# Windowed attention by whole tiles: one run of twelve transposes per tile, and another order of the first loads

**Trace summary.** How to read it: one execution, slowest core, us unless ns; L and a number is a source line. 1 busy time by engine, 2 the same in 40 slices (tenths; PEclk the granted TensorE clock), 3 DMA queues, 4 the chain that set the end, 5 groups by cost and what they waited for, 6 DMA issues and landing times.

```text
span 504.2 us, 11505 instructions
## 1 busy us (share of the span) xinstructions
PE 492.6 (98%) x4029; PEld 434.3 (86%) x4029; DVE 351.6 (70%) x1041; ACT 215.9 (43%) x580; POOL 221.4 (44%) x292
## 2 busy tenths in 40 slices
PE   6999999999999999999999999999999999999995
PEld 4777777988998999989999899998899998999984
DVE  4999998536633788745888448884478864588843
ACT  6999998646524222333222342223422233322232
POOL 4989998843321233324333343333423332433333
PEclk8999999999999999999999999999999999999999
DMA  8477774930001200021000210002010002100021
GB/s 281 142 219 229 254 242 164 334 128 0 1 1 45 81 1 1 1 63 63 0 0 0 63 63 0 0 0 63 0 62 0 0 0 63 64 1 1 0 64 66
DMA packets 19692, 34.79 MB, mean 69 GB/s; under 512 B 2736, under 2 KB 4272, under 8 KB 19648
## 3 DMA queue, kind: packets, MB, share of 16 engines
q1 hardware_dynamic: 18304, 33.51, 20.3%
q10 hardware_dynamic: 832, 0.62, 0.4%
q0 software_dynamic: 512, 0.08, 0.1%
HBM read 25.47 MB, written 8.74 MB: 68 GB/s over the span
## 4 chain that ended last, share of the span: by engine, by line
PE 96%; DMA 1%; DVE 1%; issue 1%; POOL 0%; ACTq 0%; ACT 0%; DVEq 0%
PE bank L1103 14%; PE bank L1105 13%; PE bank L1104 13%; PE bank L1205 13%; PE bank L1206 13%; PE bank L1204 13%; PE both L1158 6%; PE bank L1134 6%; PE bank L1123 4%; DMA k_sb<-in_k 1%; POOL probs L444 0%; DVE both L983 0%; ACTq L311 0%; PE both L1235 0%; DVE probs L776 0%
## 5 line engine op out<-in xcount | busy, mean ns | idle before, releaser
L497 POOL TENSOR_TENSOR g_hl<-g_tmp,g_hl 128x384 fp32r<-128x384 f32 x96 | 118.8, 1238 | 260.3 <-ACT g_hl L642 246.4
L636 ACT ACTIVATE g_tmp<-g_tmp 128x384 f32<-128x384 f32 x96 | 50.3, 524 | 209.9 <-DVE g_tmp L921 209.9
L1103 PE MATMUL bank<-xt_h,win_h 128*128 128x384 f32 x384 | 130.0, 339 | 0.4 <-issue 0.4
L1105 PE MATMUL bank<-xt_h,win_l 128*128 128x384 f32 x384 | 129.5, 337 | 0.0
L1104 PE MATMUL bank<-xt_l,win_h 128*128 128x384 f32 x384 | 128.9, 336 | 0.0
L1206 PE MATMUL bank<-wout_h,g_hl 128*128 128x512 f32 x288 | 113.6, 395 | 0.0
L1205 PE MATMUL bank<-wout_l,g_hl 128*128 128x512 f32 x288 | 113.5, 394 | 0.0
L1204 PE MATMUL bank<-wout_h,g_hl 128*128 128x512 f32 x288 | 112.6, 391 | 0.0
L921 DVE TENSOR_SCALAR g_tmp<-bank 128x384 f32<-128x384 f32 x96 | 53.0, 552 | 72.1 <-PE bank L1105 71.2
L832 DVE CUSTOM_DVE_ANT_0 both<-x_rows_sb,gates 128x512 f32<-128x512 f32 x90 | 96.7, 1116 | 0.0
L926 DVE TENSOR_TENSOR g_tmp<-bank,g_tmp 128x384 f32<-128x384 f32 x96 | 53.5, 558 | 50.7 <-ACT g_tmp L636 50.7
(11 more groups left out here) (83 smaller groups left out, 449.2 us busy)
## 6 DMA issues: line engine op xcount, KB each, us to landing
v_sb<-in_v SPq DMA_DIRECT2D x18, 256.0 KB, 3.0
q_sb<-in_q SPq DMA_DIRECT2D x17, 256.0 KB, 3.8
k_sb<-in_k SPq DMA_DIRECT2D x16, 256.0 KB, 4.2
x_rows<-x_rows_sb SPq DMA_DIRECT2D x5, 769.5 KB, 5.3
out<-x_rows_sb SPq DMA_DIRECT2D x5, 768.0 KB, 3.6
gates<-in_gs_rows SPq DMA_DIRECT2D x3, 768.0 KB, 4.2
win_raw<-in_w_in SPq DMA_DIRECT2D x8, 256.0 KB, 4.4
wout_raw<-in_w_out SPq DMA_DIRECT2D x8, 256.0 KB, 3.5
```

The source lines that it names most:

```text
L497: nc.gpsimd.tensor_tensor(g_hl[:, f % 4, 1, :], g_tmp[:, f % 2, :], g_hl[:, f % 4, 0, :].bitcast(F32), ALU.subtract).then_inc(s["g_lo"], 1)
L1103: pe.matmul(dst, ah, bh, start=(i == 0), stop=False)
L1105: last = pe.matmul(dst, al, bh, start=False, stop=end)
```

**Starting point.**

| | us |
|---|---|
| median of 3 runs | 508.24 (506.79 to 508.68) |
| profiled execution, its own time | 505.85 |
| span of that execution | 504.2 |
| busy: TensorE matmul (PE) | 492.6 |
| busy: TensorE weight load (PEld) | 434.3 |
| busy: VectorE (DVE) | 351.6 |
| busy: ScalarE (ACT) | 215.9 |
| busy: GpSimd (POOL) | 221.4 |

**Computes.**

```python
scores = np.matmul(q, k.transpose(0, 1, 3, 2)) / np.sqrt(D)
scores = np.where((rel >= 0) & (rel < 128), scores + bias, -1e9)
attn = np.exp(scores - scores.max(-1)); attn /= attn.sum(-1) + 1e-9
x = rows_of(np.matmul(attn, v))                     # 2304 x 512
h = x @ w_in                                        # 512 x 2048
x = np.where(h >= 1, h, np.where(h <= -1, 0, (h + 1) ** 2 / 4)) @ w_out
...
```

**Change tried.** In the attention a step of the pipeline is now a tile instead of a group. TensorE issues in step t the scores of both halves of tile t, the values of both halves of tile t-2, and the twelve transposes of tile t-1. The transposes fill three banks of 512 columns (four blocks each) instead of two of 384 per group; the third bank is one of the two into which the scores of even groups go, so the next tile's scores wait until it has been copied out (`pt_rest`). ScalarE copies the first bank, VectorE the second, and the third is copied by ScalarE for even tiles and by VectorE for odd ones, at the start of the step after. The product of a tile is copied out once instead of twice. At the beginning, ScalarE's queue loads the keys of tiles 0, 1 and 2 whole, the first bias row goes to the other queue, VectorE instead of ScalarE doubles the first bias rows, `ones` is set ahead of other constants, and the first group's denominators are made in two halves of two heads.

```diff
 NG = 2 * NT
-T_BACK, PV_BACK, MIX_BACK = 3, 4, 5
+T_BACK, V_BACK = 1, 2
+REST = 2
...
+        SCORES, TURN, MIXED = (bank[2:4], bank[0:2]), (bank[4], bank[5], bank[3]), bank[6:8]
 
         TURNED = bank[5:8]
...
-            return i - lag if 0 <= i - lag < NG else None
+            return i - lag if 0 <= i - lag < NT else None
+
+        def turned_bank(u, i, eng):
+
+            if i < REST:
+                after(eng, s["pv_done"], QUADS * (2 * u - 1 + i))
+            else:
+                after(eng, s["pv_done"], QUADS * 2 * u)
+            return probsT[:, DM * i:DM * i + DM], TURN[i][:, :]
...
             load_queries(sp, 0, 0, PAIRS, "qk_first")
-            load_queries(sp, 0, PAIRS, KD, "qk_in0")
+            sp.dma_start(bias_start[:, 0, 0, :], base_d[:, 0, :]).then_inc(s["base_first"], 16)
+            load_queries(sp, 0, PAIRS, KD, "q_second")
             sp.dma_start(bias_late[:, 0, 0, :], base_d[:, 2, :]).then_inc(s["base_rest"], 16)
             load_queries(sp, 1, 0, KD, "qk_in1")
             sp.dma_start(cst[:, 0:P], cst_d[:, 0:P]).then_inc(s["cst_in"], 16)
-            load_tile(2)
+            load_queries(sp, 2, 0, KD, "qk_in2")
...
-                pool.wait_ge(s["den_step"], 2 * g + 2)
                 for h in range(HG):
+                    if g == 0 and h == 0:
+                        pool.wait_ge(s["den_first"], 2)
+                    elif h == (PAIRS if g == 0 else 0):
+                        pool.wait_ge(s["den_step"], 2 * g + 2)
                     p = probs_of(g, h)
                     nc.gpsimd.tensor_scalar(p, p, rden[:, g % PZ, h:h + 1], 1.0, ALU.mult, ALU.mult).then_inc(s["scaled"], 1)
...
-            def turned_out(g):
-
-                act.wait_ge(s["pt_done"], 2 * g + 1)
-
-                after(act, s["pv_done"], QUADS * (g - 1))
-                nc.scalar.activation(probsT[:, g % 2, 0], TURN[0][:, 0:KB * P], ACT.Copy).then_inc(s["pt_act"], 1)
+            def turned_first(u):
+
+                act.wait_ge(s["pt_done"], (REST + 1) * u + 1)
+                out, turned = turned_bank(u, 0, act)
+                nc.scalar.activation(out, turned, ACT.Copy).then_inc(s["pt_first"], 1)
+
+            def turned_rest(u):
+
+                act.wait_ge(s["pt_done"], (REST + 1) * (u + 1))
+                out, turned = turned_bank(u, REST, act)
+                nc.scalar.activation(out, turned, ACT.Copy).then_inc(s["pt_rest"], 1)
 
             def attention(i):
 
-                g, turned = stage(i, 0), stage(i, T_BACK)
-                for h in range(HG):
-                    if g is not None:
-                        exps(g, h)
-                    if h == 0 and turned is not None:
-                        turned_out(turned)
+                t, turned, rest = stage(i, 0), stage(i, T_BACK), stage(i, T_BACK + 1)
+                if rest is not None and rest % 2 == 0:
+                    turned_rest(rest)
+                for half in range(2):
+                    for h in range(HG):
+                        if t is not None:
+                            exps(2 * t + half, h)
+                        if half == 1 and h == 0 and turned is not None:
+                            turned_first(turned)
...
@@ -659,23 +683,17 @@
                     split_upper(c + 1, 0)
                     split_upper(c + 1, 1)
 
-            load_keys(act, 0, 0, PAIRS, "qk_first")
-            act.dma_start(bias_start[:, 0, 0, :], base_d[:, 0, :]).then_inc(s["base_first"], 16)
-            load_keys(act, 0, PAIRS, KD, "qk_in0")
-            load_keys(act, 1, 0, KD, "qk_in1")
-            act.wait_ge(s["base_first"], 16)
-            for n in range(2):
-                h = DOUBLES[n]
-                after(act, s["bias_act"], n)
-                nc.scalar.activation(bias(0, h, 2 * h), bias(0, 0, h), ACT.Copy, scale=2.0 ** -h).then_inc(s["bias_act"], 1)
-            for i in range(NG):
-                if i == NG - 12:
+            for t in range(3):
+                load_keys(act, t, 0, KD, f"qk_in{t}" if t else "qk_first")
+            for i in range(NT):
+                if i == NT - 6:
                     act.wait_ge(s["list_written"], 16)
                 attention(i)
+            turned_rest(NT - 2)
             for f in range(BEGUN):
                 square(0, f)
-                if f < T_BACK:
-                    turned_out(NG - T_BACK + f)
+                if f == 1:
+                    turned_first(NT - 1)
...
@@ -778,42 +800,57 @@
                     scale=-0.125, scalar=3.0e38, op0=ALU.add, op1=ALU.min,
                     accum_out=nmax[:, g % PZ, h:h + 1]).then_inc(s["shifted"], 1)
 
+            def first_denominators():
+
+                dve.wait_ge(s["eps_set"], 1)
+                dve.wait_ge(s["exp_done"], PAIRS)
+                link("den_first", 1, nc.vector.tensor_reduce(rsum[:, 0, 0:PAIRS], sums[:, 0, 0:PAIRS, :], AX, ALU.add))
+                nc.vector.reciprocal(rden[:, 0, 0:PAIRS], rsum[:, 0, 0:PAIRS]).then_inc(s["den_first"], 1)
+
             def denominators(g):
 
-                z = g % PZ
-                if g == 0:
-                    dve.wait_ge(s["eps_set"], 1)
+                z, lo = g % PZ, PAIRS if g == 0 else 0
                 dve.wait_ge(s["exp_done"], HG * (g + 1))
                 after(dve, s["scaled"], HG * (g - PZ + 1))
-                link("den_step", 2 * g + 1, nc.vector.tensor_reduce(rsum[:, z, :], sums[:, z, :, :], AX, ALU.add))
-                nc.vector.reciprocal(rden[:, z, :], rsum[:, z, :]).then_inc(s["den_step"], 1)
-
-            def turned_out(g):
-
-                dve.wait_ge(s["pt_done"], 2 * g + 2)
-
-                after(dve, s["pv_done"], QUADS * (g - 1))
-                nc.vector.tensor_copy(probsT[:, g % 2, 1], TURN[1][:, 0:KB * P]).then_inc(s["pt_dve"], 1)
-
-            def mixed_out(g):
-
-                t, half = g // 2, g % 2
-                dve.wait_ge(s["pv_done"], QUADS * (g + 1))
-                nc.vector.tensor_copy(xt_all[:, t, PAIRS * half:PAIRS * half + PAIRS, :],
-                                      both[:, :].rearrange("p (m n) -> p m n", m=2)[:, :, 0:P]).then_inc(s["xt_copied"], 1)
+                link("den_step", 2 * g + 1, nc.vector.tensor_reduce(rsum[:, z, lo:HG], sums[:, z, lo:HG, :], AX, ALU.add))
+                nc.vector.reciprocal(rden[:, z, lo:HG], rsum[:, z, lo:HG]).then_inc(s["den_step"], 1)
+
+            def turned_second(u):
+
+                dve.wait_ge(s["pt_done"], (REST + 1) * u + 2)
+                out, turned = turned_bank(u, 1, dve)
+                nc.vector.tensor_copy(out, turned).then_inc(s["pt_second"], 1)
+
+            def turned_rest(u):
+
+                dve.wait_ge(s["pt_done"], (REST + 1) * (u + 1))
+                out, turned = turned_bank(u, REST, dve)
+                nc.vector.tensor_copy(out, turned).then_inc(s["pt_rest"], 1)
+
+            def mixed_out(t):
+
+                dve.wait_ge(s["pv_done"], QUADS * 2 * (t + 1))
+                nc.vector.tensor_copy(xt_all[:, t, :, :].rearrange("p (z m) n -> p m z n", z=2),
+                                      both[:, :].rearrange("p (m z n) -> p m z n", m=2, n=P)[:, :, 0:2, :]).then_inc(s["xt_copied"], 2)
 
             def attention(i):
 
-                g, done, turned, mixed = (stage(i, lag) for lag in (0, 1, T_BACK, MIX_BACK))
+                t, before, mixed, turned, rest = (stage(i, lag) for lag in (0, 1, V_BACK, T_BACK, T_BACK + 1))
+                if rest is not None and rest % 2 == 1:
+                    turned_rest(rest)
+                for h in range(HG):
+                    if h == PAIRS and before is not None:
+                        denominators(2 * before + 1)
+                    shift(2 * t, h)
+                for h in range(HG):
+                    shift(2 * t + 1, h)
+                    if t == 0 and h == 0:
+                        first_denominators()
                 if mixed is not None:
                     mixed_out(mixed)
-                if g is not None:
-                    for h in range(HG):
-                        shift(g, h)
-                if done is not None:
-                    denominators(done)
+                denominators(2 * t)
                 if turned is not None:
-                    turned_out(turned)
+                    turned_second(turned)
 
             def split_lower(c, half):
...
+                if i == SEAM:
                     dve.wait_ge(s["cst_rest"], 16)
                     nc.vector.tensor_copy(upper[:, :], cst[:, P:2 * P]).then_inc(s["const_done"], 1)
                 attention(i)
-            mixed_out(NG - MIX_BACK)
             denominators(NG - 1)
             for f in range(BEGUN):
                 clip(0, f)
-                if f < T_BACK:
-                    turned_out(NG - T_BACK + f)
-                    greater(0, f)
-                mixed_out(NG - PV_BACK + f)
-            greater(0, BEGUN - 1)
+                greater(0, f)
+                if f == 0:
+                    mixed_out(NT - 2)
+                if f == 1:
```

(136 more changed lines are left out.)

**Forecast.** The prediction took a closed loop over TensorE, VectorE and ScalarE to bound the attention: 5.65 us a tile against 4.58, on 16 tiles, +17 us; start +1 and end -1; 508.2 + 17 = 525 us, range 513 to 531.

**Effect.** New time over old: 1.0512, so slower.

| | before | changed |
|---|---|---|
| median of 6 runs, us | 507.93 (506.28 to 509.49) | 533.36 (531.64 to 536.63) |
| ratio to before | | 1.0512 [1.0486, 1.0539] |
| profiled execution, its own time / span, us | 505.85 / 504.2 | 536.63 / 535.0 |

The change makes the kernel 5.1% slower. The profiled execution is the longest of its six, so its spans show a few us more than the median does.

A forecast was written before the change was run, and what follows sets the result against it.

The forecast's parts named there:

- this loop: Attention: next tile's scores wait for the third bank's copy, which ScalarE makes after all exponentials; 5.8 us a pass.
- The size of the loop: Attention: a tile takes 5.65 us against 4.58, on 16 tiles, which adds 17 us.
- scores of a half, hand-over, first shift and maximum: Attention loop, TensorE to VectorE to ScalarE: scores 0.65 us; shift of 0.35 and maximum, with hand-overs about 0.5 in all.
- eight exponentials and the first copy: Attention loop on ScalarE: eight exponentials 3.6 us, then the first bank's 128x512 copy, about 0.55 us.
- the third copy and its hand-over: Attention loop on ScalarE: the third bank's 128x512 copy, about 0.55 us, before the next scores.
- The tile copied by VectorE: Attention: eight shifts at 0.28 us, reciprocals and three 512-column copies take about the same as 5.8 us, a little less.
- The start and the end: Start: keys 2 to 3 us sooner, but transposes need both halves scaled and scores their copy, +1 us; end: -1 us.
- The other side: Attention: early copies keep the loop within TensorE's tile; saved turns and earlier start give 502 us; faster had chance 0.09.

**Why the forecast had the direction and the cause right and the size too small.**

**The main cause.** The kernel became slower because one of the three banks into which a tile's twelve transposes go is also a bank for the scores of even groups. The scores of the next tile must wait until it has been copied out, and the copy stands in its engine's program behind all work on the tile before. That closes a loop over TensorE, VectorE and ScalarE, 6.3 us long at full clock, where TensorE's work for a tile takes 4.6. With the bank no longer shared (part of the scores left out), and the wait gone, the kernel took 511.1 us instead of 533.4; with the wait alone put back, 534.9. The forecast named this loop, and that step is shown.

Why the bank needs a wait at all: the Trainium skill (PSUM — Partial Sum Buffer, "PSUM bank collisions raise a hardware error") says that two engines may not touch the same bank in the same 32 partitions at once, even at different columns. It follows that spare columns of another bank could not take the last four transposes without a wait either; no run here shows it, since in every kernel measured waits keep the engines apart at a bank.

**The size of the loop: the step that failed.** The forecast was 525 us, at most 531, from a tile of 5.65 us in place of 4.58, 1.07 us times 16 tiles, or 17 us. With the waits filled by idle products, and so at full clock, a tile took 6.27 us; in the kernel before it took 4.77, its few short waits included. 1.5 us times 15 tiles is 22.5 us. Of the 8.4 us that the forecast fell short by, this term has 5.5, and the clock, which was not counted, isn't needed to pass 531: the two executions of the changed kernel at a granted clock of 0.999 took 531.6 and 532.0 us. The terms, 5.85 us in sum (5.8 in the forecast) against 6.33, at a tile whose third bank ScalarE copies (from the start of tile 15's scores at 103.02 us to that of tile 16's at 109.35):

| step | forecast | measured |
|---|---|---|
| scores of a half, hand-over, first shift and maximum | 0.65 + 0.5 = 1.15 | 104.59 - 103.02 = 1.57 |
| eight exponentials and the first copy | 4.15 | 108.72 - 104.59 = 4.13 |
| the third copy and its hand-over | 0.55 | 109.35 - 108.72 = 0.63 |

The two rows of ScalarE, which works without a stop there, came out right to about 0.1 us. What was too small is the passage from TensorE to VectorE. The 0.65 us for the scores was read where TensorE runs without waiting: it is the distance from one piece of work to the next. In a loop the last result counts: the sixteen matmuls and the signal took 1.17 us until VectorE's shift began. The shift, its maximum and the hand-over to ScalarE took 0.40 us, less than the 0.5 put down for them.

The tile copied by VectorE was taken as a little shorter than that; it measured 6.35 us at full clock. Its timeline (start us, us, engine, instruction; lines of other engines left out):

```profile
110.53 0.36 DVE L798 CUSTOM_DVE_ANT_0 probs<-bank,bias_late 128x192 f32<-128x192 f32 x1 [2.19 <-PE bank L1166]
...
111.44 0.36 DVE L798 CUSTOM_DVE_ANT_0 probs<-bank,bias_late 128x192 f32<-128x192 f32 x1
...
112.28 0.36 DVE L798 CUSTOM_DVE_ANT_0 probs<-bank,bias_late 128x192 f32<-128x192 f32 x1 [0.20 <-issue]
...
113.40 0.69 DVE L833 COPY xt_all<-both 128x512 f32<-128x512 f32 x1
...
114.28 0.68 DVE L822 COPY probsT<-bank 128x512 f32<-128x512 f32 x1
...
114.87 0.68 DVE L828 COPY probsT<-bank 128x512 f32<-128x512 f32 x1
```

From the first shift to the first copy, eight shifts, a reduction and a reciprocal take 2.87 us, not eight times the 0.28 us at which the shifts follow each other elsewhere and some 0.3 us, 2.5 in all. Three copies of 0.7 us follow, 2.30 us from the start of the first to the next scores, and before the first shift stand the same 1.18 us of scores.

**The granted clock, not counted.** The forecast took TensorE's times at full clock. With a stop of 1.0 to 1.6 us in nearly every tile the clock fell to its lower level, 0.50 or 1.2 of 2.4 GHz, for a part of seven of the 15 tiles, every second one from tile 2 to tile 14. Three in a row of the changed kernel (window, length, PE busy, granted clock, DMA share, GB/s):

```profile
48.63:54.96 6.33, 4.55 (x108) 1.00 0.62 196
54.96:61.99 7.03, 5.99 (x108) 0.76 0.39 126
61.99:68.62 6.63, 4.55 (x108) 1.00 0.70 211
```

The same 108 matmuls take 5.99 instead of 4.55 us at a granted clock of 0.76, and the tile 7.03 instead of 6.33. The Trainium skill (TensorE: Matmul & The Clock Gate, "Part 1: The HAM clock gate") says that the array's default is the throttled state and that activity lifts it; the trace agrees: with idle products in the waits the clock was 1.00 in all tiles. The kernel with them took 531.1 us, 2.6 us less by the ratios, with overlapping intervals. In the profiled execution a tile is 0.45 us longer than with them. The clock differs from one execution of the changed kernel to the next, from 0.976 to 0.999 over the span, and the times with it, from 536.6 to 531.6 us; of the median of 533.4 about 1.6 us go with the clock.

**The start and the end.** The forecast put 2 to 3 us of keys that land sooner against the first transposes, which need both halves scaled, and the next scores, which need their copy: +1 us in sum. In the changed kernel tile 2 began 2.6 us later than before, and two waits of TensorE just before it are as long (released by; us in total, times, longest):

```profile
PE bank L1181 <- POOL probs L457: 1.7, 1, 1.7
PE bank L1166 <- ACT probsT L619: 0.9, 1, 0.9
```

They are the two that the forecast named, but nothing was gained against them: with the new order of the first loads, bias rows and denominators alone the kernel took 507.3 us (ratio 1.0009). That is 1.6 us more than counted. Behind the start of the last tile's scores 1.0 us was gained, as counted.

As an estimate from these numbers, 22.5 us for the loop, 2.6 for the start, less 1.0 for the end, and 1.6 for the clock make 25.7 us; between the medians lie 25.4.

**The other side.** The forecast's other case, 502 us, needed a loop that stays within TensorE's tile, and counted 0.3 us a tile for fewer turns between scores, transposes and values. Without the shared bank TensorE's own tile was 4.92 - 0.45 = 4.5 us, hardly under the 4.6 before, and TensorE waited 0.45 us a tile for GpSimd's scaling, which a lag of one tile no longer hides. So the 0.3 us were not to be had even then: 511 us, still 0.8% over before, in the profiled executions more than half of it from the later start of tile 2. Whether a copy of the third bank placed earlier in its engine's program would do as well as an unshared bank was not measured.

**What to carry to other kernels.**

When two stages of a pipeline share a buffer, follow the wait that the sharing adds once round: if the release stands behind work that needs the stage which waits, the loop's length is the new period, however free each engine is. Size a loop by what passes from engine to engine, start of the first instruction to start of the next engine's, and read pitches only for engines that never stop. A wait can be tried for itself: put it into a kernel that doesn't need it, and its whole price shows.

**What the chip showed that was not expected.**

Sixteen score matmuls (eight products, each recorded as two) that pass in 0.65 us in a full stream take 1.17 us from their start to the start of the VectorE instruction that needs them. In the tile copied by VectorE that is shown above the shifts started 0.28 to 0.63 us apart: 0.63 where a reduction and a reciprocal stand between two of them, and 0.56 before the fifth, with a gap of 0.20 us that the profile gives to issue; behind a backlog they start 0.28 us apart. And after stops of 1.0 to 1.6 us a tile the granted clock was lower in some of the tiles that followed, not in all: two late tiles, 103.0 to 115.7 us, ran at 1.00 with the same stops.
